# Turning h of 14 token tiles by transfers and VectorE's 32x32 blocks instead of TensorE, with the softmax over slots tile by tile

### What does this kernel compute?

```python
out_up    = repeat(softmax(scale * q_d @ k_d.T) @ v_d, 4)     # q_d, k_d, v_d: means of 4 tokens
out_local = softmax(where(|i-j| < 4, scale * q @ k.T, -1e9)) @ v
x = (out_up + out_local).reshape(2304, 512)                   # 32 pairs of batch and head, 64 wide
h = sigmoid(x @ w_gate) * (x @ w_val)                         # 2304 x 1536
x = h @ w_out                                                 # 2304 x 512
logits = x @ phi                                              # 2304 x 32 slots
d = softmax(logits, over tokens);  slot_input = d.T @ x       # 32 x 512
slot_out[e] = relu(slot_input[e] @ w1[e]) @ w2[e]             # 8 experts of 4 slots
return softmax(logits, over slots) @ slot_out                 # 2304 x 512
```

### What was edited?

For tiles 0 to 13 `TR` is gone. Each tile's hidden rows are copied within SBUF by 16 transfers of 32 partitions x 3 x 128 floats (`HX`, on SyncE's queue), which put four column groups of each row group on the four row groups of a second buffer, `hX`. Then VectorE turns that in 32x32 blocks, in four operations of 128x384 (`HT`), into `hT`. The order of h's columns on partitions changes with it, so `gmat` and the remaining `TR` of tiles 14 to 17 take every fourth column. The groups of the slots' softmax become single tiles, but for the last two tiles, and their steps stand later: `LG` five steps behind the tile's last value and not two. `hT` has the same size; where it held two tiles it now holds `hX` and one tile.

```diff
@@ -97,13 +97,17 @@
 
         put(place_of[("gate", (i, 0))] - (1 if i == batch_tokens // P else 2) if i < t0
             else place_of[("gate", (t0 - 1, 0))] + i - t0, ("xs", i))
-    for i in range(t0):
-        for c in range(chunks):
-            put(place_of[("val", (i, c))] + 1, ("TR", (i, c)))
+    moved = t0 - 1
+    for i in range(moved):
+        n = place_of[("val", (i, chunks - 1))]
+        put(n + 1, ("HX", i))
+        put(n + 4, ("HT", i))
+    for c in range(chunks):
+        put(place_of[("val", (moved, c))] + chunks - c, ("TR", (moved, c)))
     for g, (first, size) in enumerate(groups):
         n = place_of[("val", (first + size - 1, chunks - 1))]
         if first + size < t0:
-            for at, name in ((2, "LG"), (3, "LS"), (5, "ELT"), (6, "SL")):
+            for at, name in ((5, "LG"), (6, "LS"), (7, "ELT"), (9, "SL")):
                 put(n + at, (name, g))
 
     last_c, g = chunks - 1, len(groups) - 3
@@ -131,8 +135,8 @@
         if not own:
             return True
         if "PT0" in own:
-            return others in ([], ["TR"])
-        return "PT0" not in others and len(own) + len(others) <= 4
+            return len(others) <= 1
+        return len(own) + len(others) <= 4
 
     def price(part, n, wanted):
         with_sums = units(part)[0] in ("S0", "PVd") and not {"LG", "SL"}.isdisjoint(units(after[n]))
@@ -243,7 +247,10 @@
     CG = 4
     SW = FF // CG
     GT = 2
-    GROUPS = [(i, GT) for i in range(0, TILES - 4, GT)] + [(TILES - 4, 1), (TILES - 3, 1), (TILES - 2, GT)]
+    GROUPS = [(i, 1) for i in range(TILES - 2)] + [(TILES - 2, GT)]
+    MOVED = TILES - 4
+    TB = P // 4
+    FB = CW // 4
     GROUPS_T = len(GROUPS)
     group_of = {first + t: (g, t) for g, (first, size) in enumerate(GROUPS) for t in range(size)}
     RING = 2 * S
@@ -346,7 +353,8 @@
         arriving.close()
         w_hl = sb("w_hl", [P, FC, 2, 2, KT, CW], F32R, where=tokens)
         xhl = sb("xhl", [P, NX, 2, KT, P], F32R, where=tokens)
-        hT = sb("hT", [P, FK, GT * P], where=tokens)
+        hT = sb("hT", [P, GT, FK * P], where=tokens)
+        hX = hT[:, 1, :]
         hid = sb("hid", [P, NH, FF], where=tokens)
         l4 = sb("l4", [P, GT * P], where=tokens)
         el = sb("el", [P, GT * P], where=tokens)
@@ -440,6 +448,8 @@
         gate_ready = sem("gate_ready")
         val_ready = sem("val_ready")
         low_used = sem("low_used")
+        h_in = [sem(f"h_in{i}") for i in range(4)]
+        h_turned = sem("h_turned")
         tanh_done = sem("tanh_done")
         hid_done = sem("hid_done")
         lmax_step = sem("lmax_step")
@@ -498,6 +508,12 @@
         def ring(tok):
             return tok % RING
 
+        def by_rows(t, i):
+            return hT[:, t, i * FC * FB:(i + 1) * FC * FB]
+
+        def by_block(t, k):
+            return hT[:, t, :].rearrange("p (i k n) -> p k i n", i=4, n=TB)[:, k, :, :]
+
         def pv_units(i):
 
             out_ = []
@@ -606,6 +622,15 @@
             elif name == "pool_V" and arg + 1 < PAIRS:
                 sp.wait_ge(vd_done, arg + 1)
                 load_v_pooled(sp, arg + 1)
+            elif name == "HX":
+
+                sp.wait_ge(hid_done, ff_n[arg, FC - 1] + 1)
+                wait(sp, h_turned, 4 * arg)
+                for i in range(4):
+                    own = hid[i * TB:(i + 1) * TB, arg % NH, :].rearrange("p (c g f) -> p g c f", c=FC, f=FB)
+                    for g in range(4):
+                        sp.dma_start(by_rows(1, i)[g * TB:(g + 1) * TB, :].rearrange("p (c f) -> p c f", c=FC), own[:, g, :, :])\
+                            .then_inc(h_in[i], 16)
 
 
 
@@ -717,7 +742,10 @@
                 t = group_of[i][1]
                 if c == 0 and hT_before(i) is not None:
                     wait_unit(act, ("LG", hT_before(i)))
-                copy(hT[:, 4 * c:4 * c + 4, t * P:(t + 1) * P], ub[:, :].rearrange("p (f n) -> p f n", f=4)).then_inc(free, 1)
+                if c == 0 and t == 1:
+                    act.wait_ge(h_turned, 4 * MOVED)
+                copy(hT[:, t, :].rearrange("p (i k n) -> p k i n", i=4, n=TB)[:, 4 * c:4 * c + 4, :, :],
+                     ub[:, :].rearrange("p (k i n) -> p k i n", k=4, i=4)).then_inc(free, 1)
             elif name == "LG":
                 wait_unit(act, s)
                 if arg > 0:
@@ -832,6 +860,14 @@
                 dve.wait_ge(tanh_done, n + 1)
                 nc.vector.scalar_tensor_tensor(out=here, in0=here, scalar=1.0, in1=valb[n % 2][:, :],
                                                op0=ALU.add, op1=ALU.mult).then_inc(hid_done, 1)
+            elif name == "HT":
+
+                if arg > 0:
+                    wait_unit(dve, ("LG", arg - 1))
+                for i in range(4):
+                    dve.wait_ge(h_in[i], 64 * (arg + 1))
+                    nc.vector.transpose(by_rows(0, i).rearrange("p (c j n) -> p c j n", c=FC, j=4),
+                                        by_rows(1, i).rearrange("p (c n j) -> p c j n", c=FC, j=4)).then_inc(h_turned, 1)
             elif name == "LS":
 
                 old, new = neg_max[:, 1 - arg % 2:2 - arg % 2], neg_max[:, arg % 2:arg % 2 + 1]
@@ -993,7 +1029,8 @@
                 if arg == 0:
                     pe.wait_ge(rep_done, 1)
                 for j in range(4):
-                    last = mm(ub[:, j * NS:(j + 1) * NS], g4[:, j * P:(j + 1) * P], rep[:, 0:NS], start=True, stop=True)
+                    rows = g4[:, :].rearrange("p (n j) -> p j n", j=4)[:, j, :]
+                    last = mm(ub[:, j * NS:(j + 1) * NS], rows, rep[:, 0:NS], start=True, stop=True)
                 last.then_inc(unit_ready, 1)
             elif name in ("gate", "val"):
                 (i, c), m = arg, int(name == "val")
@@ -1028,8 +1065,8 @@
                 i, c = arg
                 pe.wait_ge(hid_done, ff_n[arg] + 1)
                 for j in range(4):
-                    f = 4 * c + j
-                    last = nc.tensor.transpose(ub[:, j * P:(j + 1) * P], hid[:, i % NH, f * P:(f + 1) * P], ident[:])
+                    cols = hid[:, i % NH, c * CW:(c + 1) * CW].rearrange("p (n j) -> p j n", j=4)[:, j, :]
+                    last = nc.tensor.transpose(ub[:, j * P:(j + 1) * P], cols, ident[:])
                 last.then_inc(unit_ready, 1)
             elif name in ("LG0", "LG"):
 
@@ -1040,10 +1077,15 @@
                         continue
                     if r == 0:
                         wait_free(pe, reuse=("LG", arg))
-                    wait_free(pe, *[("TR", (first + t, r)) for t in range(size)])
+                    if first < MOVED:
+                        pe.wait_ge(h_turned, 4 * first + 4)
+                    else:
+                        wait_free(pe, *[("TR", (first + t, r)) for t in range(size)])
                     for g in range(CG):
                         f = CG * r + g
-                        last = mm(ub[g * NS:(g + 1) * NS, 0:size * P], gmat[:, f, :], hT[:, f, 0:size * P],
+                        moving = by_block(0, f) if size == 1 else \
+                            hT[:, :, :].rearrange("p t (i k n) -> p k (t i) n", k=FK, n=TB)[:, f, :, :]
+                        last = mm(ub[g * NS:(g + 1) * NS, 0:size * P], gmat[:, f, :], moving,
                                   start=r == 0, stop=r == FC - 1)
                 if name == "LG":
                     last.then_inc(unit_ready, 1)
```

### Where does the old version spend its time?

How to read it: one execution, slowest core, us unless ns; L and a number is a source line. 1 busy time by engine, 2 the same in 40 slices (tenths; PEclk the granted TensorE clock), 3 DMA queues, 4 the chain that set the end, 5 groups by cost and what they waited for, 6 DMA issues and landing times.

```text
span 554.9 us, 11675 instructions
## 1 busy us (share of the span) xinstructions
PE 516.1 (93%) x4770; PEld 387.5 (70%) x4770; DVE 224.7 (40%) x484; ACT 190.6 (34%) x498; POOL 101.8 (18%) x163
## 2 busy tenths in 40 slices
PE   5787788999999999999999999999999999999982
PEld 4565576887787787777777877778777788854432
DVE  3667465652546354434252617442223110140113
ACT  4655462433333333424151424323122212221012
POOL 6736204222142031212121212100000000000000
PEclk9889699999999999999999999999999999999997
DMA  9979941321123031111110210106006177599949
GB/s 187 245 164 194 297 124 40 79 52 38 47 48 84 1 89 47 43 47 43 47 44 19 71 46 1 27 1 227 1 0 238 67 271 278 216 395 397 400 168 340
DMA packets 86708, 71.07 MB, mean 128 GB/s; under 512 B 61312, under 2 KB 65920, under 8 KB 86656
## 3 DMA queue, kind: packets, MB, share of 16 engines
q1 hardware_dynamic: 86656, 70.33, 41.9%
HBM read 65.60 MB, written 4.72 MB: 127 GB/s over the span
## 4 chain that ended last, share of the span: by engine, by line
PE 84%; DVE 4%; ACT 4%; DMA 3%; issue 2%; SPq 1%; ACTq 0%; DVEq 0%
PE gateb L1022 27%; PE valb L1022 26%; PE unitb L1032 4%; DMA ktok<-in_k_dram 3%; PE unitb L1122 3%; PE gateb L1141 3%; PE unitb L1046 2%; PE unitb L1071 2%; PE unitb L919 2%; PE unitb L973 2%; PE unitb L954 2%; PE unitb L928 1%; PE unitb L938 1%; DVE w_hl L821 1%; PE unitb L960 1%
## 5 line engine op out<-in xcount | busy, mean ns | idle before, releaser
L1022 PE MATMUL gateb<-w_hl,xhl 128*128 128x512 f32 x648 | 164.2, 403 | 1.4 <-ACT xhl L641 1.4
L1022 PE MATMUL valb<-w_hl,xhl 128*128 128x512 f32 x648 | 162.5, 400 | 0.0
L1022 PEld LDWEIGHTS gateb<-w_hl,xhl 128*128 128x128 f32 x648 | 119.9, 190 | 31.1 <-issue 5.8
L1022 PEld LDWEIGHTS valb<-w_hl,xhl 128*128 128x128 f32 x648 | 118.5, 188 | 25.3 <-issue 1.4
L833 DVE SCALAR_TENSOR_TENSOR hid<-hid,valb 128x512 f32<-128x512 f32 x54 | 37.1, 686 | 119.5 <-PE valb L1022 119.5
L712 ACT ACTIVATE hid<-gateb 128x512 f32<-128x512 f32 x54 | 32.3, 597 | 152.4 <-PE gateb L1022 152.4
L1032 PE MATMUL unitb<-ident,hid 128*128 128x128 f32 x216 | 32.1, 272 | 2.6 <-DVE hid L833 2.6
L630 POOL TENSOR_TENSOR vd<-v 72x256 f32<-72x256 f32 x16 | 12.6, 790 | 116.0 <-PE unitb L954 99.0
L1032 PEld LDWEIGHTS unitb<-ident,hid 128*128 128x128 f32 x216 | 26.4, 140 | 10.1 <-issue 3.8
L641 ACT ACTIVATE hT<-unitb 128x512 f32<-128x512 f32 x54 | 31.8, 594 | 2.1 <-PE unitb L1032 2.1
L622 POOL TENSOR_TENSOR qd<-qT 128x144 f32<-128x144 f32 x16 | 8.4, 526 | 111.6 <-ACT qT L641 111.6
(11 more groups left out here) (171 smaller groups left out, 624.0 us busy)
## 6 DMA issues: line engine op xcount, KB each, us to landing
ew_low<-in_moe_w_dram SPq DMA_DIRECT2D x19, 1024.0 KB, 11.5
ew_high<-in_moe_w_dram SPq DMA_DIRECT2D x13, 1024.0 KB, 7.2
vloc<-in_v_dram SPq DMA_DIRECT2D x64, 80.0 KB, 2.5
qtok<-in_q_dram SPq DMA_DIRECT2D x32, 144.0 KB, 2.8
ktok<-in_k_dram SPq DMA_DIRECT2D x32, 144.0 KB, 2.8
v<-in_v_dram SPq DMA_DIRECT2D x16, 288.0 KB
out_dram<-outs SPq DMA_DIRECT2D x18, 256.0 KB, 3.0
xraw<-in_moe_w_out_dram SPq DMA_DIRECT2D x12, 256.0 KB, 4.4
```

What stands on the lines that cost most here:

```text
L1022: last = mm(bank[:, :], xhl[:, i % NX, x, kk, :], w_hl[:, c, m, w, kk, :], start=j == 0, stop=j == len(order) - 1)
```

### How long did it take before?

| what | us |
| --- | --- |
| time, median of 3 | 555.28 |
| the profiled execution's own time | 556.82 |
| its span | 554.9 |
| TensorE matmuls busy | 516.1 (93%) |
| TensorE weight loads busy | 387.5 (70%) |
| VectorE busy | 224.7 (40%) |
| ScalarE busy | 190.6 (34%) |
| GpSimd busy | 101.8 (18%) |
| transfers, share of 16 DMA engines | 41.9% |
| chain that ended last: share on TensorE | 84% |

### What did the forecast say?

The prediction took TensorE to set the pace, other engines counting only if it waits. Removing 25 us and adding 8 gave 538 us; 3 us of waits made it 541, with 531 to 556 as the range.

### Faster or slower?

The edit cost 1.9% of the run time.

The changed kernel takes 565.1 us, the median of 4 runs (564.63 to 565.26), beside 554.71 for the kernel before. The ratio is 1.0188, with a 95% interval from 1.0154 to 1.0221: slower by about 10 us, where 541 us was forecast.

The account below looks back on a forecast made before the run.

Parts of the forecast that it names:

- What removing the turns brings: On TensorE, three turns of h in each of 14 tiles go: 42 turns at 0.6 us, 25 us, nearly all on the path.
- What single tiles add: On TensorE, 14 single tiles replace seven pairs: logits 6 us more, column sum, turned exponentials and slot sums 2 us more.
- I allow 3 us of waits: TensorE's logits follow the block turns by one step: 3 us of waits, mostly where attention crowds VectorE or SyncE.
- VectorE's load: Four block turns and seven more rounds of small softmax operations put VectorE near 30 of 50 us, which fits.
- The strongest way to the other side: VectorE stands behind late transfers, TensorE waits about 2 us a tile or more: 28 us, 566 us; slower overall had 0.12.
- SyncE's queue: Sixteen transfers a tile at 0.43 to 0.65 us each occupy it 7 to 10 us, of some 20 us a tile.
- net gain: On TensorE, 25 us removed less 8 us added: a gain of 17 us, giving 538 us before waits.

### Why was the prediction wrong?

**The main cause.** I forecast 541 us, and the kernel took 565.1, against 554.7 before. TensorE waited 12.4 us, in 14 tiles, for VectorE's block turns: a product and four turns of 837 ns, 3.7 us together, had to fit into one feed-forward step of 2.65 us. With the slots' steps placed one feed-forward step later and nothing else changed, the kernel took 549.3 us. With the steps left where the change had put them and the turns reading adjacent floats (545 ns each, 2.55 us with the product; the logits are thereby other ones) it took 551.8. Both take away the same wait, with 16 and 13 us of the time, so this cause is shown. The 16 hold some 3 us of waits for banks and, by the traces, some 3 us of a higher granted clock too.

**What removing the turns brings: right.** I said 42 turns at 0.6 us, 25 us. TensorE's time in turns fell from 29.6 to 5.7 us in the feed-forward stretch. (Of the 23.9 us, 2.3 were gaps behind turns that now stand elsewhere.)

**What single tiles add: the sum right, its parts not.** I said 6 us for the logits and 2 for the rest. The four softmax units together took 34.2 us and not 26.1, 8.1 more. But the logits were only 1.5 us of it: I had said that a single tile repeats a pair's 1.02 us of weight loads in full, and it took 0.62. The other three units, small ones repeated seven times more, were 6.6.

**The step that failed: "I allow 3 us of waits".** I had the right fact beside it, that the logits follow the block turns by only one step, and did not put numbers on the race. I added up VectorE's load (near 30 of 50 us; it measured 31.98) and took room in the sum for room at the deadline. An engine busy for 64% of the time still made TensorE wait in every tile. The block turn had no row in the profile before, and the prediction gave it no time of its own; it took 0.84 us, of which 0.3 is the stride of four floats. Without the stride the race is just won: 2.55 us against 2.65, with 0.2 us of waits over all tiles.

**What was not in the sum at all: the banks.** With single tiles there are twice as many column sums, whose bank is free only after a maximum on VectorE and an exponential and a copy on ScalarE, and the change also let attention's turns stand right behind them, among four banks taken in turn. Attention's turns (of its local and its pooled probabilities) took 7.0 us more; the idle time ahead of the pooled ones shows 7.1 us, of which 1.9 had been there before. With attention's turns kept away from the column sums, and all else as changed, that idle time fell by 2.4 us and the kernel took 560.5 us, 4.6 less. The later placing of the slots' steps cured 3.5 of the 7.0 too.

**Not in the sum either: the clock.** In the feed-forward stretch the changed kernel ran 10.2 us at half the granted clock and the kernel before none; one value took 5.49 and one gate 4.59 us there instead of 3.0, about 4 us in all. Why the clock fell stays open: TensorE had idled just ahead both times, but the kernel before idled 2.2 us ahead of the first place and kept its clock. Put together, the stretch was to be 14 us shorter and was 8.5 longer. Of these 22 us, about 9 are waits for block turns beyond the 3 allowed, 7 attention's turns and their banks, 4 the half clock, and 1 the turns of h, which gave 23.9 and not 25.

**The strongest way to the other side had nearly the right time and the wrong cause.** I gave 566 us for late transfers that hold up VectorE. The transfers were not late: VectorE idled 0.1 us in all ahead of the block turns. When they were issued two steps later, on top of the later softmax steps, VectorE waited 17.3 us for them and the kernel took 561.3 and not 549.3 us. So the mechanism exists and starts beyond the slack that the change had left. SyncE's queue was read nearly rightly: 16 transfers took 10.3 to 11.7 us there, for which I had said 7 to 10, but of some 25 us a tile and not 20.

**Why even the mended kernel stays at 549 and not 538.** Of the 17 us forecast as net gain it has about 6 (7.6 in the feed-forward stretch of the traces). By the groups of weight loads in that stretch it keeps the gain of 23.7 us in turns and pays 6.5 for single tiles and 3.5 in attention's turns. The last 6.0 are in the gates and values: 18 more changes from 128-column loads to smaller ones directly behind a gate or value, at 0.3 us, are 5.4, and 3.4 us at half clock made one value 1.6 us longer; the rest of these rows took about 1 us less. A part of the changes existed before too, behind turns: a turn of h ahead of smaller loads held TensorE 0.75 us and not 0.56, 12 times, which is 2.3 us. So the changes cost about 3 us more than before, not 5.4. A transpose put ahead of 28 of them moved the gap, 0.29 us, behind itself and made the kernel 5 us slower.

**What stays open.** What the single tiles would cost without any change of attention's places was not tried: the hidden ring holds three tiles, and with the logits five steps later a pair's slot sum would come after the ring's reuse. With TensorE turning h as before, the single tiles in these places took 570.4 us, 16 over the kernel before. In that are 5.8 us more of waits for the hidden tile, which the changed kernel doesn't have, and 10.2 us at half clock. What lowers the granted clock, and whether the change does, stays open as well.

### What carries over to other kernels?

When work moves from the engine that sets the pace to another one, ask not whether that engine has room in its sum, but how long it takes from its last input to the result, and how much the pacing engine does in that time: 3.7 us against 2.65 cost 12 us, and one step of distance gave it all back. Give every operation without a row a bound with its access pattern, and look at every buffer that a longer chain now holds, for a wait that the profile calls "issue" can be a bank that another unit has not yet given back. Then check what the removed work had stood between. And before a gain of a few us is put down to an edit, look where in the trace the time went, and at which granted clock: a stride that seemed to cost 5 us cost 1.4.

### What did the runs show of the hardware?

A block turn of 128x384 float32 took 837 ns with reads four floats apart and 545 ns with adjacent ones; a weight load of 128x128 in a float32 transpose took 205 and 143 ns by the same difference, but a turn of four such loads held TensorE 0.58 and 0.56 us. A change from loads of 128 columns on 128 rows to ones of 32 or 64 columns or 64 rows left 0.35 us between the weight loads behind a gate or value, 0.29 behind a single transpose and 0.17 behind four. At half the granted clock a run of 12 matmuls of 128x512 took 5.49 us in place of 3.03. A transfer of 48 KB within SBUF held SyncE's queue for 0.60 us and landed after 2.0 us.
